# Raw data of a block loaded mid-unit into two homes, its first four rows one unit earlier, and sums copied by VectorE

### What does this kernel compute?

```python
for t in range(S):
    state = alpha[:, :, t, :, None] * state + np.einsum('bhd,bhe->bhde', k[:, :, t], v[:, :, t])
    y[:, :, t] = np.einsum('bhd,bhde->bhe', q[:, :, t], state)
x = y.transpose(0, 2, 1, 3).reshape(3072, 384)
h = x @ w_in1                                   # (384, 2048)
x = np.where(h >= 1, h, np.where(h <= -1, 0.0, (h + 1) ** 2 / 4)) @ w_out1
h = x @ w_in2
out = (h * np.clip(h + 3.0, 0.0, 6.0) / 6.0) @ w_out2
```

### What does the change do?

The raw data of the blocks get two homes (alpha: ba0 and ba1; q: x_mid 5 and odd_q; k: x_mid 6 and 4 in turn), with a semaphore for each home, and SyncE loads them between the attention's loads instead of ScalarE in slots 12 to 14; those of unit 1 are loaded at the start. For units 3 to 6, rows 0 to 3 stand in slots 12 to 15 of the unit before, and the other rows, block_ends and key_ends stand one to three slots earlier; unit 7 has rows 0 and 1 there. GpSimd's operations are tied to the row that they follow, so over_second is issued in row 7's slot instead of row 8's, in every unit. The copies of a unit's sums out of acc_ps (finish) move from ScalarE to VectorE. The scores still have one home, sS.

```diff
 GROUPS = 2 * ROWS // SUB
-def block_slots():
-    return {1: (0, 1), 2: (2,), 4: (3,), 5: (4, 5), 6: (6, 7), 7: (8,), 8: (9,), 9: (10,), 10: (11,)}
+EARLY = {(-2, 1): (0, 1), (-2, 2): (2,), (-2, 4): (3,), (-2, 5): (4, 5), (-2, 6): (6, 7), (-2, 7): (8,), (-2, 8): (9,),
+         (-2, 9): (10,), (-2, 10): (11,)}
+STEADY = {(-3, 12): (0,), (-3, 13): (1,), (-3, 14): (2,), (-3, 15): (3,), (-2, 1): (4, 5), (-2, 2): (6, 7),
+          (-2, 4): (8,), (-2, 5): (9,), (-2, 7): (10,), (-2, 8): (11,)}
+FINAL = {(-3, 14): (0,), (-3, 15): (1,), (-2, 1): (2,), (-2, 2): (3,), (-2, 4): (4, 5), (-2, 5): (6, 7), (-2, 7): (8,),
+         (-2, 8): (9,), (-2, 9): (10,), (-2, 10): (11,)}
+def rows_at(u, s):
+    return [(b, i) for b in range(UNITS)
+            for i in (EARLY if b < 3 else STEADY if b < UNITS - 1 else FINAL).get((u - b, s), ())]
+def ends_at(u, s):
+    return [u + 2] if u + 2 < UNITS and s == (7 if 3 <= u + 2 < UNITS - 1 else 9) else []
+def keys_at(u, s):
+    return [u + 2] if u + 2 < UNITS and s == (10 if 3 <= u + 2 < UNITS - 1 else 11) else []
 def place(s):
...
                     sp.wait_ge(s_yp, n - 1)
                 sp.dma_start(pT[0:R, slot], d_p[:, p]).then_inc(s_S[slot], 16)
+            def next_alpha(b):
+                if b >= 2:
+                    sp.wait_ge(s_qt, 3 * (b - 1))
+                    sp.wait_ge(s_kh, 5 * (b - 1))
+                    sp.wait_ge(s_dpad, b - 1)
+                if b < UNITS:
+                    raw(sp, ba[b % 2], alpha, b, s_ra[b % 2])
+            def next_q(b):
+                if b >= 2:
+                    sp.wait_ge(s_qo, 32 * (b - 1))
+                if b < UNITS:
+                    raw(sp, bq[b % 2], q, b, s_rq[b % 2])
+            def next_k(b):
+                done = b - 1 if b < UNITS - 1 else b
+                if done > 0:
+                    sp.wait_ge(s_ko, 32 * done)
+                    sp.wait_ge(s_kend, done)
+                if b < UNITS:
+                    raw(sp, bk[b], k, b, s_rk[b % 2])
             def gap(a):
                 sp.wait_ge(s_y, 2 * PAIRS * a + 2)
                 if a:
...
                 if unit_ok(a):
                     load_kS(n + 1)
                     load_tm(n + 1)
+                    next_q(b + 1)
                     load_kS(n + 2)
                     gap(a)
                     load_S(n + 2)
                     load_v(n + 2)
                     load_tm(n + 2)
+                    if b + 1 < UNITS - 1:
+                        next_k(b + 1)
                     load_kS(n + 3)
                     load_S(n + 3)
                     load_v(n + 3)
                     load_tm(n + 3)
+                    next_alpha(b + 1)
                 if unit_ok(b):
                     n = PAIRS * b
                     if b:
...
                     write_e(b)
                     load_kS(n)
                     load_tm(n)
+                    if b + 1 == UNITS - 1:
+                        next_k(b + 1)
                     write_S(b)
                     load_S(n)
                     if b:
...
                     t0 = (u - UNITS) * U + c * P
                     sp.dma_start(out[t0:t0 + P, :], stage[c][:, :]).then_inc(s_out[c], 16)
-            raw(sp, bk, k, 0, s_rk)
-            raw(sp, ba, alpha, 0, s_ra, (2, 3))
+            raw(sp, bk[0], k, 0, s_rk[0])
+            raw(sp, ba[0], alpha, 0, s_ra[0], (2, 3))
             sp.wait_ge(s_pzero, 1)
             for p in range(PAIRS):
                 sp.dma_start(d_p[:, p], pT[0:R, 0]).then_inc(s_dzero, 16)
+            next_q(1)
+            next_k(1)
+            next_alpha(1)
             for u in range(-2, UNITS - 1):
                 unit(u)
             sp.wait_ge(s_qt, 3 * UNITS)
...
                     src = v[0, 2 * ORDER[n] + h, 0:U, :]
                     act.dma_start(vv[r0:r1, n], src.rearrange("(c t) d -> t c d", t=CHUNK)).then_inc(s_v[n], 16)
-            def next_alpha(b):
-                act.wait_ge(s_qt, 3 * b)
-                act.wait_ge(s_kh, 5 * b)
-                act.wait_ge(s_dpad, b)
-                raw(act, ba, alpha, b, s_ra)
-            def next_q(b):
-                act.wait_ge(s_qo, 32 * b)
-                raw(act, bq, q, b, s_rq)
-            def next_k(b):
-                act.wait_ge(s_ko, 32 * b)
-                act.wait_ge(s_kend, b)
-                raw(act, bk, k, b, s_rk)
             def w_high(j):
                 hi, _, src = group_parts(j)
                 act.wait_ge(s_wraw[j % STAGES], staged_count(j))
...
                     act.wait_ge(s_g_free, s - 2)
                 copy(g_hi[:, s % 3, :], h_ps[:, s % HBANKS, 0:U], scale=1.0 if s < L2 else 1.0 / 6.0).then_inc(s_ghi, 1)
-            def finish(u):
-                if u == 5:
-                    act.wait_ge(s_qo, 32 * UNITS)
-                if u == 6:
-                    act.wait_ge(s_ko, 32 * UNITS)
-                    act.wait_ge(s_kend, UNITS)
-                for c in range(KM):
-                    if c < KM - 1:
-                        act.wait_ge(s_acc, u * (KM - 1) + c + 1)
-                    else:
-                        act.wait_ge(s_g_free, (u + 1) * FS)
-                    if u < UNITS:
-                        dst = x_mid[:, u, c, :]
-                    else:
-                        dst = stage[c][:, :]
-                        if u > UNITS:
-                            act.wait_ge(s_out[c], 16 * (u - UNITS))
-                    copy(dst, acc_ps[:, c, 0:U]).then_inc(s_acc_free, 1)
-            raw(act, bq, q, 0, s_rq)
-            raw(act, ba, alpha, 0, s_ra, (0, 1))
+            raw(act, bq[0], q, 0, s_rq[0])
+            raw(act, ba[0], alpha, 0, s_ra[0], (0, 1))
             load_v0(0)
             load_v0(1)
             for j in range(STAGES):
...
                     g_high(u * FS + s + LAG)
                 if u < 0:
                     outputs(u + 1, s)
-                if unit_ok(u + 3):
-                    if s == 12:
-                        next_alpha(u + 3)
-                    if s == 13:
-                        next_q(u + 3)
-                    if s == 14:
-                        next_k(u + 3)
-                if u >= 0 and s == FS - 1:
-                    finish(u)
-            for s in range(L2, LAST):
-                if s + LAG < LAST:
-                    gate(s + LAG)
-                    g_high(s + LAG)
-                if s % FS == FS - 1:
-                    finish(s // FS)
+            for s in range(L2 + LAG, LAST):
+                gate(s)
+                g_high(s)
         @block.vector
         def _(dve):
             def row(b, i):
                 if i == 0:
-                    dve.wait_ge(s_rq, 64 * (b + 1))
-                    dve.wait_ge(s_rk, 64 * (b + 1))
+                    dve.wait_ge(s_rq[b % 2], 64 * (b // 2 + 1))
+                    dve.wait_ge(s_rk[b % 2], 64 * (b // 2 + 1))
                     if b:
                         dve.wait_ge(s_eo, 32 * b)
                 else:
...
                         levels(n)
                     if part == 1:
                         keep(n)
-                if unit_ok(b):
-                    for i in block_slots().get(s, ()):
-                        row(b, i)
-                    if s == 9:
-                        block_ends(b)
-                    if s == 11:
-                        key_ends(b)
+                for b, i in rows_at(u, s):
+                    row(b, i)
+                for b in ends_at(u, s):
+                    block_ends(b)
+                for b in keys_at(u, s):
+                    key_ends(b)
             def join(s):
                 dve.wait_ge(s_sq, s + 1)
...
                     ins = nc.vector.scalar_tensor_tensor(g_lo[:, s % 3, :], h_ps[:, s % HBANKS, 0:U], 1.0 / 6.0, high,
                                                          ALU.mult, ALU.subtract)
                 ins.then_inc(s_glo, 1)
+            def finish(u):
+                if u == 5:
+                    dve.wait_ge(s_qo, 32 * (UNITS - 1))
+                if u in (4, 6):
+                    dve.wait_ge(s_ko, 32 * (u + 2))
+                    dve.wait_ge(s_kend, u + 2)
+                for c in range(KM):
+                    if c < KM - 1:
+                        dve.wait_ge(s_acc, u * (KM - 1) + c + 1)
+                    else:
+                        dve.wait_ge(s_g_free, (u + 1) * FS)
+                    if u < UNITS:
+                        dst = x_mid[:, u, c, :]
+                    else:
+                        dst = stage[c][:, :]
+                        if u > UNITS:
+                            dve.wait_ge(s_out[c], 16 * (u - UNITS))
+                    nc.vector.tensor_copy(dst, acc_ps[:, c, 0:U]).then_inc(s_acc_free, 1)
             nc.vector.memset(pT[:, :, :, :], 0.0).then_inc(s_pzero, 1)
             nc.vector.memset(at_ps[:, :, :], 0.0)
...
             def slot(u, s):
                 a, b = u + 1, u + 2
                 k, part = place(s)
-                at = {i: s for s, rows in block_slots().items() for i in rows}
```

(82 more changed lines are left out.)

### What does the profiler show before the change?

The page is one execution under the profiler, slowest core; times in us unless marked ns, Lnnn a source line. Parts: engine busy times, 40 slices in busy tenths (PEclk is TensorE's granted clock), DMA queues, the critical chain, the costliest instruction groups (busy, mean ns, idle before and its releaser), DMA issues.

```text
span 1086.2 us, 24095 instructions
## 1 busy us (share of the span) xinstructions
PE 958.4 (88%) x9864; PEld 931.8 (86%) x9864; DVE 597.4 (55%) x1176; ACT 438.4 (40%) x849; POOL 261.4 (24%) x296
## 2 busy tenths in 40 slices
PE   0025669999999999999999999999999999999998
PEld 0025668998989889988899999999999999999998
DVE  6637649688586685875864447533333333333332
ACT  1001425544544445444455455433333333333333
POOL 5233332353332322533320124210101010101000
PEclk9999989999999999999999999999999999999999
DMA  8563762642735426336334314000000000000000
GB/s 188 145 124 64 159 119 43 154 79 63 153 64 137 85 43 164 77 93 117 61 92 73 74 37 131 23 1 23 1 22 23 1 23 1 22 1 23 1 22 22
DMA packets 164909, 74.61 MB, mean 69 GB/s; under 512 B 132864, under 2 KB 150976, under 8 KB 164800
## 3 DMA queue, kind: packets, MB, share of 16 engines
q1 hardware_dynamic: 154576, 57.15, 23.5%
q10 hardware_dynamic: 10224, 15.93, 6.4%
HBM read 51.12 MB, written 20.74 MB: 66 GB/s over the span
## 4 chain that ended last, share of the span: by engine, by line
PE 60%; issue 18%; POOL 8%; DVE 6%; DMA 3%; ACT 3%; ACTq 2%; SPq 0%; POOLq 0%; DVEq 0%
PE h_ps L516 10%; PE acc_ps L516 9%; PE h_ps L518 9%; PE h_ps L517 9%; PE acc_ps L517 9%; PE acc_ps L518 9%; ACTq L238 2%; DVE prod L760 2%; POOL ba L957 2%; POOL x_mid L951 2%; DVE h_ps L885 1%; POOL q L1015 1%; ACT g L669 1%; PE at_ps L458 1%; ACT g L672 1%
## 5 line engine op out<-in xcount | busy, mean ns | idle before, releaser
L885 DVE SCALAR_TENSOR_TENSOR h_ps<-g,h_ps 128x384 f32<-128x384 f32 x256 | 143.4, 560 | 287.6 <-ACT g L674 179.4
L582 ACT ACTIVATE g_hi<-h_ps 128x384 fp32r<-128x384 f32 x256 | 125.5, 490 | 168.9 <-DVE h_ps L885 168.2
L674 ACT ACTIVATE g<-h_ps,half_bias 128x384 f32<-128x384 f32 x128 | 74.5, 582 | 170.6 <-PE h_ps L518 170.6
L516 PE MATMUL acc_ps<-g_hi,wb_hi 128*128 128x384 f32 x384 | 136.5, 356 | 7.2 <-ACT x_mid L582 6.2
L516 PE MATMUL h_ps<-x_hi,wa_hi 128*128 128x384 f32 x384 | 137.3, 357 | 0.0
L518 PE MATMUL h_ps<-x_hi,wa_lo 128*128 128x384 f32 x384 | 133.5, 348 | 0.0
L517 PE MATMUL h_ps<-x_lo,wa_hi 128*128 128x384 f32 x384 | 133.5, 348 | 0.0
L517 PE MATMUL acc_ps<-g_lo,wb_hi 128*128 128x384 f32 x384 | 130.3, 339 | 0.0
L518 PE MATMUL acc_ps<-g_hi,wb_lo 128*128 128x384 f32 x384 | 130.0, 339 | 0.0
L669 ACT ACTIVATE g<-h_ps,half_bias 128x384 f32<-128x384 f32 x128 | 74.6, 582 | 133.5 <-PE h_ps L518 112.0
L517 PE MATMUL acc_ps<-wa_lo,g_hi 128*128 128x384 f32 x384 | 128.3, 334 | 0.0
(11 more groups left out here) (125 smaller groups left out, 1729.2 us busy)
## 6 DMA issues: line engine op xcount, KB each, us to landing
pT<-d_p SPq DMA_DIRECT2D x32, 168.0 KB, 2.9
x_mid<-in_q ACTq DMA_DIRECT2D x32, 144.0 KB, 3.9
d_k<-x_mid SPq DMA_DIRECT2D x16, 288.0 KB, 2.5
d_q<-x_mid SPq DMA_DIRECT2D x16, 288.0 KB, 3.2
d_e<-prod SPq DMA_DIRECT2D x16, 288.0 KB, 3.8
kS<-d_e SPq DMA_DIRECT2D x64, 72.0 KB, 3.1
tm<-d_q SPq DMA_DIRECT2D x64, 72.0 KB, 2.9
tm<-d_k SPq DMA_DIRECT2D x64, 72.0 KB, 2.7
```

The source lines that it names most:

```text
L516: nc.tensor.matmul(out_ap, hi_l, hi_r, start=start, stop=False, skip_group_check=True)
L582: return nc.scalar.activation(dst, src, ACT.Copy, **kw)
L674: nc.scalar.activation(g[:, s % 2, :], h_ps[:, s % HBANKS, 0:U], ACT.Relu, bias=half_bias[:, 1:2], scale=1.0).then_inc(s_sq, 1)
L885: nc.vector.scalar_tensor_tensor(full, g[:, s % 2, :], ops[0], full, ops[1], ops[2]).then_inc(s_g, 1)
```

### What were the times without the change?

| | |
|---|---|
| median of 3 runs (lowest, highest) | 1086.58 us (1083.9, 1088.3) |
| profiled execution, its own time | 1088.13 us |
| its span | 1086.2 us |
| TensorE busy | 958.4 us (88%) |
| VectorE, ScalarE, GpSimd busy | 597.4, 438.4, 261.4 us (55%, 40%, 24%) |
| TensorE busy in 0 to 130 us | 35.2 us |
| TensorE busy in 170 to 650 us | 459.1 us of 480 |
| TensorE busy in 650 to 1086 us | 433.3 us of 436 |
| mean granted TensorE clock, whole span | 0.984 |

### What happened to the run time?

The kernel now needs 1.9% more time.

The changed kernel took 1108.11 us (1103.8 to 1109.07) where the kernel before took 1086.5 us: a ratio of 1.0193, 95% interval 1.0159 to 1.0227. It is slower by about 21.6 us.

What follows compares the result with a forecast made beforehand. TensorE was taken to bound the kernel, busy 958.4 us of the 1086.2 us span. A credit of about 33 us against a debit of 39 us put it 6 us slower than 1086.58 us: 1092 us, range 1066 to 1110.

Steps and rivals of the forecast that it cites:

- VectorE will stand still for about 10 us at row 0: Row 0 in slot 12 wants sS near 417.7 us, the previous block's store lands near 427.5 us; VectorE waits about 10 us.
- the store's landing: Key ends finish near 410.3 us instead of 413.6 us, and the score store lands near 427.5 us instead of 431.96 us.
- The gate's work for two slots ahead hides some 5 us: Of VectorE's wait of about 10 us at row 0, gate work hides some 5 us and the rest reaches TensorE.
- the late gate: VectorE's wait at row 0, beyond the some 5 us hidden by gate work two slots ahead, reaches TensorE.
- The debit: Loss from rows ahead: about 9 us in each of three units, 12 us in the first, nearly nothing in the last; 39 us.
- Rows and copies pile up at the unit's end for 2 to 3 us: At the unit's end, rows 1 to 3 and the copies, now on VectorE, add 2 to 3 us more.
- the copies' old 6.2 us: TensorE's four waits for ScalarE's copy of the sums, 6.2 us, listed among what the change can remove.
- The scaling behind row 7 removes the waits for the kept scores: GpSimd scales the keys slots earlier; TensorE's waits of about 1.9 us in each of six units, 11.6 us, can go.
- The credit for the clock: After waits for the kept scores the granted clock is low for a few us; estimated gain 10 us over the units.
- Some 5 us from the opening: At the opening, raw loads no longer collide with the key and score stores, gaining some 5 us.
- Credit: Total gain from removed TensorE waits, the low clock behind them and the opening, put at about 33 us.
- The strongest way to the other side: Store lands sooner without raw loads, two slots hide the wait, time about 1062 us; chance of a faster kernel 0.33.

### Why was the prediction right about the direction and too small in size?

**The main cause of the 21.6 us: rows 0 to 3 of the next block in slots 12 to 15 of the unit before.** With the rows alone put back in their own unit (and the block and key ends with them) the kernel took 1052.23 us, 2.8% less than the kernel before, where the changed kernel was 1.9% above it. The rows ahead cost 4.7%, about 51 us, and hide a gain of about 30 us in the rest of the change. Three chains carry about 47 of the 51 us:

- *The one home of the scores.* Row 0 stands on VectorE until the last block's score store has landed, five times, 35.1 us in all; the gate of the first layer stands behind it. With a second home alone the kernel took 1079.8 us (ratio 0.9970), 24 us less by ratio.
- *The order on GpSimd.* In slot 13 the decay of the keys, which waits for row 1, stood ahead of the third piece of x_lo (the low part of the next unit's input), which TensorE needs in slot 14. TensorE waited for it four times, 37.2 us in all. With that one order turned the kernel took 1089.2 us (ratio 1.0052), 15 us less, though VectorE waited as long as ever (35.7 us). With both edits it took 1060.57 us (ratio 0.9811), 41 us less.
- *The copies behind row 3.* With both edits, and the copies of the sums back on ScalarE, it took 1054.13 us (ratio 0.9760), another 5.5 us. The last 0.4%, between this kernel and the one with the rows at home, lies within the intervals.

**Point by point.**

- *VectorE will stand still for about 10 us at row 0, as the scores have one home.* Right as to the wait, the place and the units; a little too long. It measured 9.8, 6.8, 7.9, 6.5 and 4.2 us in units 0 to 4. The step that was off is the store's landing: it was taken as nearly unchanged, and in unit 3 it went from 18.3 us behind the key ends to 13.4 us. About 2 us of that is the store itself: the median one landed 2.2 us after its issue, 4.3 us before, and it is 2.2 us in all runs with the raw loads on SyncE, the one with the rows at home among them. Another 2.7 us lie ahead of it, in the store of the key ends, whose loads back went out 2.9 us behind the key ends instead of 5.6 us; with the rows at home it is 5.5 us in that unit, so this part goes with the earlier schedule and not with the raw loads. The eight issues themselves took 5.3 us (5.7 us before), so the wait could not vanish.
- *The gate's work for two slots ahead hides some 5 us, and the rest reaches TensorE.* Right for that path: with x_lo made ahead of the decay, VectorE's waits of 10.3, 6.6, 8.8 and 6.6 us left 6.4, 3.3, 5.6 and 3.4 us on TensorE. Some 3 to 4 us were hidden.
- *The step that failed: the late gate was taken for the only way from VectorE to TensorE.* Row 1 also holds GpSimd, and GpSimd holds x_lo. This path has no slack of two slots: the operation is needed one slot after its own. It turned 18.6 us of waits into 37.2 us. The debit was put at 39 us, and 51 us were measured. Turning the one order gave back 15 us; what is left, 36 us against the kernel with the rows at home, is the part that the prediction had counted.
- *Rows and copies pile up at the unit's end for 2 to 3 us.* Right in kind, and smaller: the copies held TensorE for 9.0 us in six units where they had held it for 6.2 us in four, and 5.5 us came back with the copies on ScalarE. The prediction had put the copies' old 6.2 us among the credits; in the changed kernel that did not come, and with the rows at home 0.4 us were left.
- *The scaling behind row 7 removes the waits for the kept scores, and the low clock behind them.* Right. These waits fell from 11.6 to 0.8 us, and the scaling one slot earlier, put alone into the kernel before, gave 1067.9 us (ratio 0.9862), some 15 us: half of the 30 us that the parts other than the rows are worth. The credit for the clock, 10 us on top of 11.6 us, was too high. By these medians 3 us are left for it; in the profiled execution of the kernel before, four of the six waits were followed by some 3.5 us at 0.52, which costs about 1.7 us each, 7 us in all (an estimate).
- *Some 5 us from the opening.* It was 7.8 us, for the reason given: with no raw loads beside them (ScalarE had issued these from 39.7 to 49.4 us), the stores and loads of unit 0 landed sooner. The key ends were done at 40.9 us before and 41.1 us after, and TensorE's first use of the keys loaded back (before, then after) came 5.7 us earlier:

```profile
56.12 1.53 PE L404 MATMUL at_ps<-ident,tm 96*112 96x96 f32 x8 [32.12 <-DMA tm<-d_k]
```

```profile
50.41 1.53 PE L460 MATMUL at_ps<-ident,tm 96*112 96x96 f32 x8 [26.18 <-DMA tm<-d_k]
```

  SyncE's stores and loads of unit 1 (before, then after) show what was left of it there:

```profile
115.33 0.83 SPq L244 DMA_DIRECT2D d_k<-x_mid  x2
...
122.53 0.83 SPq L297 DMA_DIRECT2D kS<-d_e  x2
```

```profile
111.06 0.83 SPq L269 DMA_DIRECT2D d_k<-x_mid  x2
...
116.99 0.83 SPq L322 DMA_DIRECT2D kS<-d_e  x2
```

  The stores start 4.3 us earlier, and the load behind the key ends 5.5 us earlier.
- *The sum.* Credit 33 us forecast, about 30 us measured (the kernel with the rows at home); debit 39 us forecast, 51 us measured. The direction was right, and the time, 1108 us, lay 16 us above the 1092 us that were forecast, inside the range and near its end of 1110 us. With GpSimd's order turned the kernel was 0.5% slower than the kernel before, just the 6 us of the forecast: apart from the path that was left out, the sum held. That it came out so close is in part luck, as the credit was 3 us too high and the debit 3 us with it.
- *The strongest way to the other side, a sooner store hidden by the two slots,* came half true: the store landed 5 us sooner than in the kernel before. It did not help enough, as 3 to 6 us still came through the gate in each of four units, and more through GpSimd.

What moved a wait's price beside its length is the clock. Behind the wait of 8.2 us for x_lo in unit 3 the granted clock was 0.50 for 5.0 us, and matmuls started 0.32 us apart instead of 0.17 us. The Trainium skill, page "TensorE: Matmul & The Clock Gate", section "What's actually happening", says that a gate passes only part of the pulses of a 2.4 GHz clock and that idle TensorE is at 1.2 GHz; the trace agrees as to the two levels.

### What carries over to other kernels?

When work is moved earlier, list everything that its first instruction writes, and ask when the last reader of each buffer is done: doubling the homes of the inputs is not enough while the output (here the sums) has one home and its reader is a store that lands 13 us behind the key ends. Then list what stands behind the moved work on every engine that takes part in it, not only on the one that computes it: here a 1 us piece on GpSimd with no tie to the rows cost 15 us, as it stood behind them in the queue. And test a bundled change in parts: with one part left out, a change that cost 1.9% gained 2.8%.

### What was unexpected of the hardware?

The same idle gap did not always lower the clock. In the kernel before, TensorE waited 1.94 us in each of six units for the kept scores, then ran some 60 small attention matmuls (48 rows by 48 columns) and went on with full 128-row ones. Behind the wait at 252.4 us the granted clock was 1.00 through the small matmuls and 0.52 from 256.0 to 259.5 us. It was as low behind three more of these waits, and stayed at 1.00 behind the two others, as behind the one at 323.2 us:

```profile
250.00:256.00 6.00, 4.06 (x136) 3.63 (x126) 5.90 (x8) 1.66 (x4) 0.91 (x1) 1.00 0.01 3
256.00:259.50 3.50, 3.50 (x14) 3.50 (x13) 2.58 (x10) 1.27 (x3) 0.00 (x0) 0.52 0.25 42
...
328.00:331.00 3.00, 3.00 (x19) 3.00 (x18) 2.55 (x7) 1.60 (x3) 0.00 (x0) 1.00 0.14 26
```

With two homes for the sums it waited 3.13 or 3.14 us for x_lo in four units and went straight on with full 128-row matmuls. The clock stayed at 1.00 behind three of these waits, as behind the one at 267.6 us, and fell to 0.50 behind the fourth, at 411.4 us:

```profile
266.00:270.60 4.60, 1.57 (x10) 1.25 (x8) 2.44 (x4) 0.69 (x3) 3.09 (x3) 1.00 0.28 20
270.60:276.00 5.40, 5.29 (x30) 5.16 (x30) 3.21 (x5) 2.71 (x5) 1.68 (x2) 1.00 0.38 91
...
416.00:419.20 3.20, 3.20 (x12) 3.20 (x11) 2.62 (x4) 1.00 (x2) 0.99 (x1) 0.50 0.34 85
```

So here neither the length of the wait nor the size of the matmuls behind it decides alone, and ten executions of this one kernel had mean clocks from 0.986 to 0.995. What does decide was not tried.

A copy of 384 columns out of PSUM took 548 ns on VectorE and 498 ns on ScalarE (medians), so moving it cost VectorE little more than it had cost ScalarE. The Trainium skill, page "VectorE: DVE Perf Modes", section "Specifications", says that VectorE sits closer to SBUF and ScalarE closer to PSUM; the trace agrees in sign, by 50 ns, and no run shows that the place is the reason.
